# The bonus term of units 4 to 11: from matrix products to the diagonal of the scores

### What does this kernel compute?

```python
def _attn_ref(r, k, v, w, u):            # B 2, H 8, S 768, D 48
    ...
    for t in range(S):
        kt, vt, rt, wt = (k[:, :, t], v[:, :, t], r[:, :, t], w[:, :, t])
        cur = np.einsum('bhd,bhe->bhde', u[None] * kt, vt)
        y[:, :, t] = np.einsum('bhd,bhde->bhe', rt, state + cur)
        state = wt[:, :, :, None] * state + np.einsum('bhd,bhe->bhde', kt, vt)
    return y
def _moe_ref(x, ...):                    # x: y with its heads side by side, 384 wide
    ...                                  # xk, xr mix x with the token before
    k = np.maximum(xk @ w_k, 0.0)
    v = k * k @ w_v
    r = 1.0 / (1.0 + np.exp(-(xr @ w_r)))
    return r * v
def _moe2_ref(x, ...):
    ...                                  # gate over tokens, then x + gated @ w_out
```

### What does the change do?

From unit 4 on (`BY_TOKEN = 2 * N`) `r` and `k` are also loaded with one token to a partition, in place of the values that were multiplied with the bonus. GpSimd multiplies them with each other and with `u` (loaded once, `u_tok`), VectorE sums over a head's 48 elements (`own`) and writes the sums on the diagonal of `att` before the mask of earlier tokens is written; the products of `att` with the values then hold the bonus. TensorE's bonus products of units 4 to 11, the split into high and low, and ScalarE's part of it go; the output is copied out of PSUM rather than added to. The diagonal of the identity is copied to `same` by ScalarE. Positions in the engines' lists are in the diff.

```diff
-            def weighted(un):
...
-            def weighted_low(un):
...
+            def own_products(un):
+
+                rt, kt = inw[:, un % 3, R_TOK], inw[:, un % 3, K_TOK]
+                pool.wait_ge(s_in[un % 3], 16 * (un // 3 + 1))
+                pool.tensor_tensor(rt, rt, kt, ALU.mult).then_inc(pair_done, 1)
+                pool.wait_ge(s_u, 16)
+                pool.wait_ge(pair_done, late(un) + 1)
+                pool.tensor_tensor(rt, rt, u_tok[:], ALU.mult).then_inc(tok_done, 1)
...
-            products(4)
+            own_products(4)
             pool.wait_ge(kin_done, 6)
-            products(5)
+            own_products(5)
             pool.wait_ge(y_done, 5)
             key_low(1, 0)
             pool.wait_ge(rin_done, 7)
             for n in range(1, KG):
                 key_low(1, n)
-            weighted(6)
-            weighted_low(6)
+            own_products(6)
             for s in range(2, STAGES):
                 a, b = 2 * s + 2, 2 * s + 3
                 if b < NU:
-                    weighted(b)
-                    weighted_low(b)
-                for n in range(KG):
+                    own_products(b)
+                for n in range(2):
                     key_low(s, n)
                 if a + 2 < NU:
-                    weighted(a + 2)
-                    weighted_low(a + 2)
+                    own_products(a + 2)
+                for n in range(2, KG):
+                    key_low(s, n)
...
             def outputs(un, following=None):
 
-                bonus(un)
                 if following is not None:
                     add_state(un, True)
...
                     key_high(s, 3)
                     flag_out(s + 1)
                     hand_on(act, b, 1)
-                    weighted_high(b + 1)
                     mix(s + 1)
                     keys(b + 1)
...
+            def own_weights(un):
+
+                by_head = inw[:, un % 3, R_TOK].rearrange("p (h d) -> p h d", h=HEADS)
+                dve.wait_ge(tok_done, late(un) + 1)
+                dve.tensor_reduce(own[:, late(un)], by_head, AX.X, ALU.add).then_inc(own_done, 1)
+
+            def own_weights_in(un):
+
+                dve.wait_ge(s_att, 3)
+                dve.wait_ge(same_done, 2)
+                dve.wait_ge(own_done, late(un) + 1)
+                dve.wait_ge(y_mm, un - 1)
+                dve.tensor_tensor(
+                    att[:, un % 2].rearrange("p h g b t -> p (h g) b t")[:, :, 0:2],
+                    same[:].unsqueeze(1).unsqueeze(1).to_broadcast([P, PAIRS, 2, HC]),
+                    own[:, late(un)].rearrange("p (x b) -> p x b", b=2).unsqueeze(3).to_broadcast([P, PAIRS, 2, HC]),
+                    ALU.mult).then_inc(own_in, 1)
...
+                if un >= BY_TOKEN:
+                    dve.tensor_copy(X[:, s % 2, :, b, 1:C + 1], blocks(y_bank(un))[:, 0:KT]).then_inc(main_done, 1)
+                    return
                 dve.tensor_tensor(X[:, s % 2, :, b, 1:C + 1], blocks(y_bank(un))[:, 0:KT],
                                   blocks(inw[:, un % 3, VF])[:, 0:KT], ALU.add).then_inc(main_done, 1)
...
                 elif s == 1:
                     scan_on(b)
+                    own_weights(a)
                     scan_back(b)
+                    own_weights_in(a)
                     mask(a)
                     queries(b)
-                    bonus(a)
+                    own_weights(b)
+                    own_weights_in(b)
                     scan_on(a + 2)
                     output(a)
                     add_on(a)
                     mask(b)
                     scan_back(a + 2)
                     queries(a + 2)
-                    bonus(b)
                     output(b)
                     add_on(b)
+                    own_weights(a + 2)
+                    own_weights_in(a + 2)
                     mask(a + 2)
                     carry(b)
                     step_before(s + 1)
...
                 elif s < STAGES - 1:
-                    bonus(a)
+                    own_weights(b)
+                    own_weights_in(b)
                     if a + 2 < NU:
                         scan_on(a + 2)
                     output(a)
...
                         queries(a + 2)
-                    bonus(b)
+                        own_weights(a + 2)
                     output(b)
                     carry_on(b)
                     if a + 2 < NU:
+                        own_weights_in(a + 2)
                         mask(a + 2)
```

More of the change, by code:

```diff
@@ L29, with unit_size, unit_at @@
 VF = slice(W1 + 2 * WIDE, UNIT)
+HEADS = 2 * PAIRS
+BY_TOKEN = 2 * N
+def unit_size(un, tok):
+    return W1 + 2 * WIDE + 2 * tok if un >= BY_TOKEN else UNIT
+def unit_at(un, tok):
+    return sum(unit_size(x, tok) for x in range(un))
 HC = C // 2
@@ L38, with build @@
 REST = 16
-def build(nc, r, k, v, w, u, units, vT, params, w_k, w_v, w_r, w_in, wsgT, b_sg, w_out, outT):
+def build(nc, r, k, v, w, u, units, vT, params, u_rows, w_k, w_v, w_r, w_in, wsgT, b_sg, w_out, outT):
     B, H, S, D = r.shape
@@ L48, in build @@
     DH = DFF // 2
-    assert B == N
+    assert B == N and H == HEADS
+    TOK = H * D
+    R_TOK = slice(W1 + 2 * WIDE, W1 + 2 * WIDE + TOK)
+    K_TOK = slice(R_TOK.stop, R_TOK.stop + TOK)
     STAGES = S // C
@@ L80, in put @@
             return t, at + n
-        inw, e = put("inw", 0, [3, UNIT])
+        inw, e = put("inw", 0, [3, K_TOK.stop])
         vb, e = put("vb", e, [3, VALUES, 2, SLOT])
@@ L94, in build @@
         k_in, e = put("k_in", e, [2, WIDE])
-        rk_at = e
         rkp, e = put("rkp", e, [2, WIDE])
-        rk_l, _ = put("rk_l", rk_at, [2, WIDE], FR)
         k_tok, e = put("k_tok", e, [2, PAIRS, P])
@@ L104, in build @@
         y3, e = put("y3", e, [2, C])
-        moves, _ = put("moves", e, [KT, P])
-        rk_h, e = put("rk_h", e, [2, WIDE], FR)
-        heads, e = put("heads", e, [2, P], FR)
+        u_tok, _ = put("u_tok", e, [TOK])
+        moves, e = put("moves", e, [KT, P])
+        same, e = put("same", e, [HC])
+        own, e = put("own", e, [NU - BY_TOKEN, HEADS])
         junk, e = put("junk", e, [PAIRS, C])
@@ L229, in bonus_place @@
                 return dense[:, 0:2, 0:STATE]
[L230 to L234, removed]
+            return ps[:, :, 0:STATE]
         def score_banks(un):
@@ L278, in build @@
             "prod_done", "inv_done", "suffix_done", "rkp_done", "rin_done", "kin_done"))
-        rku_done, rkh_done, rkl_done, heads_done = (sem(n) for n in ("rku_done", "rkh_done", "rkl_done", "heads_done"))
+        s_u, same_done, pair_done, tok_done, own_done, own_in = (sem(n) for n in (
+            "s_u", "same_done", "pair_done", "tok_done", "own_done", "own_in"))
         c_mm, kt_mm, sc_mm, u_mm, y_mm, flag_mm, last_mm, moved_mm = (sem(n) for n in (
@@ L357, in build, with late @@
         BY_SCALAR = [(N * s + 1, 1) for s in (1, 2)]
-        WIDE_FROM = 3 * N
+        def late(un):
+            return un - BY_TOKEN
         def given(eng, s):
@@ L521, in load_unit @@
                     sp.wait_ge(checked, un - 2)
-                sp.dma_start(inw[:, un % 3], units[:, un * UNIT:(un + 1) * UNIT]).then_inc(s_in[un % 3], 16)
+                    if un - 3 >= BY_TOKEN:
+                        sp.wait_ge(own_done, late(un - 3) + 1)
+                at, size = unit_at(un, TOK), unit_size(un, TOK)
+                sp.dma_start(inw[:, un % 3, 0:size], units[:, at:at + size]).then_inc(s_in[un % 3], 16)
             def load_v(un):
@@ L609, in _ @@
                 load_part(sp, j)
+            sp.wait_ge(moved_mm, N)
+            sp.dma_start(u_tok[:], u_rows).then_inc(s_u, 16)
             for s in range(STAGES - 1):
@@ L672, in products @@
                                    inw[:, un % 3, W1 + WIDE:W1 + 2 * WIDE], ALU.mult).then_inc(rkp_done, 1)
-            def weighted(un):
[L676 to L684, removed]
-            def weighted_low(un):
-                pool.wait_ge(rkh_done, un - WIDE_FROM + 1)
-                pool.tensor_tensor(rk_l[:, un % 2], rkp[:, un % 2], rk_h[:, un % 2], ALU.subtract).then_inc(rkl_done, 1)
+            def own_products(un):
[5 more added lines that the diff above has]
+                pool.tensor_tensor(rt, rt, u_tok[:], ALU.mult).then_inc(tok_done, 1)
             def key_low(s, n):
@@ L787, in scores @@
                 pe.wait_ge(att_done, un)
-                pe.wait_ge(bonus_done, un if un in (4, 6) else 2)
+                pe.wait_ge(bonus_done, min(un, BY_TOKEN) // N * N)
                 pe.wait_ge(y_done, 2)
@@ L808, in keys_by_step @@
                 pe.wait_ge(ktok_done, states(un))
-                if un > WIDE_FROM:
-                    pe.wait_ge(bonus_done, un)
                 for g in range(PAIRS):
@@ L825, in bonus @@
                     emptied(pe, ("k", 0, KS[2][1]))
[L826 to L829, removed]
+                else:
                     pe.wait_ge(att_done, un + 1)
[L831 to L845, removed]
                 for n in range(PAIRS // 2):
```

(31 more changed lines are left out.)

### Where does the old version spend its time?

How to read it: one execution, slowest core, us unless ns; L and a number is a source line. 1 busy time by engine, 2 the same in 40 slices (tenths; PEclk the granted TensorE clock), 3 DMA queues, 4 the chain that set the end, 5 groups by cost and what they waited for, 6 DMA issues and landing times.

```text
span 309.7 us, 7483 instructions
## 1 busy us (share of the span) xinstructions
PE 303.8 (98%) x2932; PEld 287.3 (93%) x2932; DVE 200.3 (65%) x347; ACT 163.6 (53%) x338; POOL 112.3 (36%) x107
## 2 busy tenths in 40 slices
PE   7999999999999999999999999999999999999996
PEld 2689899999999999999999998999999989999995
DVE  5989999996998989495261479926436265034332
ACT  6479986872875677458667947551113045311100
POOL 7450340128069225705501506732231058122310
PEclk9999999999999999999999999999999999999999
DMA  7999009006400730140060460000001200000012
GB/s 220 403 411 392 33 17 371 6 8 214 171 10 4 257 127 8 24 175 9 0 244 20 139 240 33 0 0 2 0 0 56 100 0 2 0 0 2 1 51 104
DMA packets 11178, 29.85 MB, mean 96 GB/s; under 512 B 1216, under 2 KB 5888, under 8 KB 9856
## 3 DMA queue, kind: packets, MB, share of 16 engines
q1 hardware_dynamic: 10720, 28.85, 25.4%
q10 hardware_dynamic: 416, 0.45, 0.4%
HBM read 26.45 MB, written 2.36 MB: 93 GB/s over the span
## 4 chain that ended last, share of the span: by engine, by line
PE 95%; DVE 3%; DMA 1%; issue 0%
PE dense L980 37%; PE dense L401 5%; PE dense L399 5%; PE dense L400 5%; PE puy L401 3%; PE puy L399 3%; PE ps L399 3%; PE puy L400 3%; PE ps L401 3%; PE ps L400 3%; PE dense L1064 3%; PE ps L801 2%; PE puy L929 2%; PE puy L884 2%; PE puy L905 2%; PE pkt L401 2%
## 5 line engine op out<-in xcount | busy, mean ns | idle before, releaser
L696 POOL TENSOR_TENSOR k_l<-sq,k_h 128x512 fp32r<-128x512 f32 x22 | 30.4, 1388 | 32.0 <-ACT sq L1381 24.4
L980 PE MATMUL dense<-xkr_h,wk_h 128*128 128x256 f32 x144 | 38.6, 291 | 0.0
L980 PE MATMUL dense<-xkr_h,wk_l 128*128 128x256 f32 x144 | 36.0, 283 | 0.0
L762 POOL TENSOR_TENSOR gated_l<-gf,gated_h 128x384 fp32r<-128x384 f32 x16 | 16.2, 1011 | 46.4 <-ACT gated_h L1534 36.4
L980 PE MATMUL dense<-k_h,wv_h 128*128 128x256 f32 x120 | 31.4, 289 | 0.0
L1534 ACT CAST gated_h<-gf 128x384 fp32r<-128x384 f32 x16 | 8.2, 514 | 42.9 <-DVE gf L1954 42.9
L980 PE MATMUL dense<-k_h,wv_l 128*128 128x256 f32 x120 | 30.7, 283 | 0.0
L980 PE MATMUL dense<-xkr_l,wk_h 128*128 128x256 f32 x144 | 30.4, 283 | 0.0
L980 PEld LDWEIGHTS dense<-xkr_h,wk_h 128*128 128x128 f32 x144 | 27.6, 191 | 0.4
L980 PEld LDWEIGHTS dense<-xkr_h,wk_l 128*128 128x128 f32 x144 | 26.7, 192 | 0.0
L980 PEld LDWEIGHTS dense<-k_h,wv_h 128*128 128x128 f32 x120 | 23.0, 192 | 0.4
(11 more groups left out here) (259 smaller groups left out, 917.2 us busy)
## 6 DMA issues: line engine op xcount, KB each, us to landing
inw<-in_units SPq DMA_DIRECT2D x10, 1026.5 KB, 7.5
vb<-in_vT SPq DMA_DIRECT2D x12, 384.0 KB, 7.8
wsg_raw<-in_wsgT SPq DMA_DIRECT2D x1, 2304.0 KB, 8.3
out_y<-y_out SPq DMA_DIRECT2D x12, 192.0 KB, 1.9
wk_raw<-in_moe_w_k SPq DMA_DIRECT2D x3, 512.0 KB, 11.1
wv_raw<-in_moe_w_v SPq DMA_DIRECT2D x4, 384.0 KB, 9.0
win_raw<-in_moe_w_in SPq DMA_DIRECT2D x3, 512.0 KB, 5.0
inw<-in_units SPq DMA_DIRECT2D x2, 512.0 KB, 5.2
```

The lines of the kernel that those rows point to most:

```text
L696: pool.tensor_tensor(k2_l[:, 2 * n:2 * n + 2], sq[:, j % 2].rearrange("p (g t) -> p g t", g=2), k2_h[:, 2 * n:2 * n + 2], ALU.subtract).th ...
L762: pool.tensor_tensor(gated_l[:, x, cols], gf[:, ng % 2], gated_h[:, x, cols], ALU.subtract).then_inc(gl_done, 1)
L980: return pe.matmul(pm[bk][:, n * T:(n + 1) * T], weight[:, t, cols], inputs[:, t], start=first, stop=last, skip_group_check=True)
```

### How fast was the old version?

| what | before |
|---|---|
| time, median of three runs | 311.39 us |
| span of the profiled execution | 309.7 us |
| TensorE busy, share of the span | 303.8 us, 98% |
| VectorE busy | 200.3 us, 65% |
| ScalarE busy | 163.6 us, 53% |
| GpSimd busy | 112.3 us, 36% |
| chain that ended last, share on TensorE | 95% |
| granted TensorE clock | 1.000 |
| VectorE busy in 56 to 82, 82 to 106, 106 to 129 us | 22.48, 22.63, 18.68 us |

### What happened to the run time?

Change in run time: +1.2%.

The changed kernel takes 314.97 us (median of four runs, 314.69 to 315.23) against 311.37 us before: the ratio is 1.0115, 95% interval 1.0104 to 1.0127. It is slower by 3.6 us.

The account below looks back on a forecast made before the run. The prediction took TensorE, busy 303.8 of 309.7 us, to bound the kernel. From 311.4 us it took off 4.6 for the bonus products and added 2.8 given back at units 7 and 8: 309.6 us, range 307.2 to 311.9.

Parts of the forecast that it names:

- What the products on TensorE were worth: Units 4 to 11: dropping TensorE's bonus products saves about 0.6 us a unit, 4.6 us for eight units.
- Unit 4's diagonal: Units 4 and 5: VectorE's writing of the diagonal, priced as a 512-element product at 0.69 us; no TensorE loss there.
- The end of stage 1: Unit 6's products follow GpSimd's key splits; VectorE's mixing for stage 2 slips from 76.33 to near 78.5, costing about 2 us.
- VectorE's extra work: Per unit, about 1.1 us of new VectorE work against a bonus product that goes: some 0.5 us longer, where almost full.
- From stage 3 on: VectorE has room there (18.7 of 23 us), so four units keep their saving of 0.6 us each.
- The path to "slower": VectorE's 2.3 us lateness grows 0.5 us in units 5, 7, 8; TensorE waits it and its lead: 312.3 us, chance 0.17.

### Why was the prediction wrong?

Predicted were 309.6 us, 307.2 to 311.9, with "faster" at 0.66; measured were 314.97 us against 311.37 before. The main cause: the new work stands on VectorE ahead of the mask that TensorE waits for, in a stage in which VectorE has no slack, and it waits there for two operations that stand late in the lists of ScalarE (the copy of the identity's diagonal, `same`) and GpSimd (unit 6's products of `r`, `k` and `u`). With both moved forward in those lists, and no operation added or dropped, the kernel took 310.10 us: the two positions are worth 4.87 us. Without the bonus of units 4 to 11 it took 306.99 us; the 3.11 us between these two are what the new work costs when neither of those waits is left. With VectorE's part for units 4 and 5 left out besides, it took 307.79 us: some 2.5 of the 3.11 us are gone, by each run's distance to the kernel before as it ran beside it.

Step by step, the changed kernel falls behind the one without the bonus by 4.3 us in units 4 and 5, by 2.5 us at the start of stage 2 and by 0.7 us in units 7 and 8. The forecast had nothing for the first, about 2 us for the second and 0.8 us for the third. The miss is the first term.

**What the products on TensorE were worth: right.** 4.6 us were said, by 0.6 us for each of eight units; leaving the whole bonus of these units out gave 4.24 us.

**Unit 4's diagonal: the step that failed, because it was not there.** The prediction priced VectorE's writing of the diagonal by its duration (0.69 us), put its effect on TensorE in units 4 and 5 at nothing, and did not follow its operands. One of them, `same`, is a constant, but ScalarE made it only at 61.81 us, after its check of unit 5. VectorE waited 1.39 us for it, the writing took 1.24 us, and TensorE stood for 2.48 us and then ran part of the next 8 us at the lower clock (0.63 granted from 64 to 68 us). Measured by the kernel before, TensorE went from 0.50 us early at unit 4 to 3.31 us late at unit 5, a loss of 3.8 us; by the kernel without the bonus it lost 4.3. In the kernel before, ScalarE made another constant at that very place, and it hurt nobody, since only unit 6 read it. With the copy alone moved forward the loss in units 4 and 5 was 1.6 us in place of 4.3, and the kernel took 313.68 us, 1.3 us less than the change.

**The end of stage 1: right mechanism, the loss a little larger.** The wait of VectorE for unit 6's products behind GpSimd's key splits was named. The lateness was priced with the key splits ending at 72.7 us as before and the mixing starting near 78.5. But these splits wait for unit 6's queries on VectorE, so all that VectorE lost in unit 4 delayed them as well: they ended at 76.3, VectorE stood idle for 4.40 us, and the mixing started at 82.39. TensorE was late by then too, so it lost 2.5 us from there to unit 6's state products; about 2 us were said. The loss came sooner than said: the prediction put it at the scores of unit 7, but TensorE met it in the dense products of stage 2, where it waited up to 1.01 us at a time for VectorE, and only 0.2 us were added by unit 7's scores. It came on top of the first loss. With unit 6's products alone moved forward the kernel took 313.03 us, 1.9 us less than the change. Up to unit 8 a further 0.7 us was lost; 0.8 us were said.

**VectorE's extra work: named, but taken as 0.5 us a unit.** The difference in duration between the new operations and the old one on VectorE was the wrong measure. The old product stood behind the mask and the queries; the new operations stand ahead of them, on the way to what TensorE waits for, and TensorE, with 0.6 us a unit less to do, gets there sooner. That their place counts and not their number alone is argued from the lists; no run moved them. In stage 1 about the whole time of the four operations for units 4 and 5 counted: with the copy and unit 6's products both moved forward, TensorE was still idle for 2.0 of the 12 us from 60 to 72, and for 0.46 us where that work was left out. The sum looked for losses from the end of stage 1 on; the runs put this one at units 4 and 5.

**From stage 3 on: right in kind, a little less in size.** Said were 0.6 us for each of four units. Between unit 8 and unit 10 the changed kernel gained 0.95 us on the one before, and between unit 10 and the end some 0.4 us. Against the kernel without the bonus, TensorE's lag does not grow between unit 8 and unit 10 (7.66 us at both): there the new work is free, where VectorE has slack (18.68 of 23 us in the kernel before).

**The path to "slower": not the one that was taken.** Slower was given 0.17, at 312.3 us, by a lateness of VectorE of 2.3 us at the end of stage 1 that grows by 0.5 us in each of units 5, 7 and 8. With the 4.6 us saved these terms make 310.6 us; the lead of TensorE that was to make up the rest has 0.3 us in the rows. The lateness starts sooner, in unit 4, and with a wait of 1.39 us for an operand.

**The lower clock: open.** That the lower clock behind the hole costs something by itself is a natural reading of the trace after. With unit 6's products early and the hole of 2.5 us filled with idle matmuls, the clock stayed at 1.00 and TensorE was 1.0 us sooner at unit 6 and still at unit 8. The time was 312.89 us against 313.03 without the filling; in the profiled execution the lead was lost in stage 4, behind transfers that landed up to 1.2 us later. So about 1 us of the loss in stage 1 went with the clock in that kernel; whether the end would come sooner by it is not shown.

### What carries over to other kernels?

When work moves from a full engine to others, don't price it by the durations of the new operations alone. For each one, go through its operands, see at which place of which engine's list they are made, and count where it stands before the operation that the full engine waits for; a constant made late costs as much as a slow product. A saving on the full engine also brings it sooner to every point where it meets the second-fullest, so read that engine's slack in the stretch and not over the span. And two waits in one chain do not add: here the two moves gave 1.3 and 1.9 us alone and 4.87 us together. A move is not free either: unit 6's products, moved forward, lengthened an operation of VectorE in the fullest stretch (2.03 us for 1.23) and put TensorE back by some 0.9 us there.

### What did the hardware show that was not expected?

Some of VectorE's operations with two inputs in SBUF (the on-chip memory of the engines) took longer where they met GpSimd's products. With the copy and unit 6's products both moved forward, a scan that takes 1.23 us alone took 2.03, and the scaling of queries took 1.36 us in place of 0.68. The scan started at 65.40, GpSimd's product ended at 66.34 (65.07 + 1.27), and 66.34 + 1.23 = 67.57, where the scan ended at 67.43: nearly as if it had stood still until GpSimd was done. The Trainium skill, in "SBUF — State Buffer", section "SBUF: two separate sides", says that VectorE and GpSimd take turns at a shared pair of ports, each for a whole instruction, and counts VectorE operations with two SBUF inputs among those that do so against a GpSimd operation that reads SBUF; this trace agrees to 0.14 us. The writing of unit 4's diagonal in the changed kernel is another case: it began at 62.39 beside a product that ended at 63.08, and took 1.24 us in place of 0.69. So a product on GpSimd has a price on VectorE where it overlaps such an operation. With the copy alone moved forward the scan met no product and took 1.23 us, and TensorE was 1.05 us sooner at unit 6's transposes (77.33 against 78.38).

In the changed kernel TensorE was busy up to 62.4 us, idle for 2.48 us and busy again, and the granted clock then fell from 2.4 to 1.2 GHz (0.50 in each of the stretches 66 to 67 and 67 to 68 us, 1.00 again from 69): the score products there took 1.58 us for 0.85. With the identity's diagonal early, where TensorE's holes at that place were 0.48 and 0.63 us, the clock was 1.00 in these stretches.
